# Position bias of an attention and experts kernel: second layer in plain fp32 on four column strips, first layer on four row strips

### Which function is being tuned?

```python
B, H, S, D = q.shape                                  # 4, 8, 576, 64
scores = scale * np.matmul(q, k.transpose(0, 1, 3, 2))
pos = np.arange(S)
rel = (pos[:, None] - pos[None, :]).astype(np.float32)
psi_rel = np.log1p(np.abs(rel))
psi_i = np.log1p(np.maximum(pos[:, None].astype(np.float32), 1.0))
x = (psi_rel / psi_i)[..., None]
h = np.maximum(x @ w1 + b1, 0.0)                      # 32 hidden values
bias = h @ w2                                         # 8 heads
scores = scores + bias.transpose(2, 0, 1)[None, :, :, :]
```

### What does the change do?

The bias block is rewritten; `attention` changes only in how it loads a bias tile.

- The unit of work is a step `s` of 8192 positions, 41 of them (`STEPS_A`), in order of memory: 16 chunks of 512 positions, four on the 128 table rows' four strips of 32 rows, times four groups inside a strip.
- First layer: four matmuls per step of 512 columns in bf16, each on its own strip of 32 rows of `w1s` and of `x_buf` (128 x 512), two for each PSUM tile `hid`. `p` = 2s and 2s + 1 are the two PSUM tiles of a step.
- ScalarE takes the relu of tile 2s, VectorE of tile 2s + 1; each is read once and written as fp32 (`hid_sb`).
- Second layer: four plain fp32 matmuls per step, weights w2 (128 x 32) in each of the four column strips, hidden values streaming in 512 columns, results on 32 partitions each of `res`.
- `res` is moved to `out_sb` (ring of four) by ScalarE in two steps of three, by VectorE in the third, and SP stores every step with one DMA (rows of 512 floats; 64 partitions in the last step).
- The bound, the scaling and the fp16 splits are gone from VectorE's first chain, the zero fills from POOL. The loop of SP issues the load of step s + 2, then the store of step s - 2. The tiles of head 0 are loaded in between, the fifth at the end of the block behind the wait for the last store.
- `bias_rows` is now [8, 576 x 576]; a bias tile is 128 rows of 576 floats as before, the fifth takes two DMAs of 64 rows.

```diff
+                def load(s):
+                    when(sp, hid_made, 2 * (s - X_RING) + 2)
+                    sp.dma_start(x_buf[s % X_RING][:], table[s]).then_inc(x_in[s % X_RING], 16)
+                def store(s):
+                    move_wait(sp, s)
...
+                    sp.dma_start(chunks[first:first + parts // HEADS], out_sb[s % OUT_RING][0:parts]
+                                 ).then_inc(stored[s % OUT_RING], 16)
...
+                for s in range(STEPS_A + 2):
+                    if X_RING <= s + 2 < STEPS_A:
+                        load(s + 2)
+                    if s >= 2:
+                        store(s - 2)
+                    t, ready = divmod(s, STEPS_A_TILE)
+                    if ready == 5 and 0 < t <= TAIL_TILE:
+                        wait_stored(STEPS_A_TILE * t)
+                        load_bias_tile(sp, ak, bias_flat, 0, t - 1)
+                wait_stored(STEPS_A)
+                load_bias_tile(sp, ak, bias_flat, 0, TAIL_TILE)
...
-                    if e == 0:
-                        pe.wait_ge(x_in[r], 16 * q + 16)
-                    when(pe, lo_made, 2 * (3 * q + r) + e - 2)
+                    if e == 0:
+                        pe.wait_ge(x_in[s % X_RING], 16 * (s // X_RING + 1))
+                    if p >= 3:
+                        pe.wait_ge(relu_made[(p - 3) % 2], (p - 3) // 2 + 1)
                     for half in range(2):
-                        last = pe.matmul(hid[b][:, at], w1s[:, :, :],
+                        rows = slice(TABLE_ROWS * (2 * e + half), TABLE_ROWS * (2 * e + half + 1))
+                        last = pe.matmul(hid[p % 3][:, half], w1s[rows, :], x_buf[s % X_RING][rows, :],
                                          start=True, stop=True)
...
-                    for quad in range(QUADS // 2):
...
-                        pe.matmul(out, hid_hi[b][:, rows], w2h[:], start=True, stop=False)
-                        pe.matmul(out, hid_hi[b][:, rows], w2l[:], start=False, stop=False)
-                        last = pe.matmul(out, hid_lo[b][:, rows], w2h[:], start=False, stop=True)
+                    if s >= 2:
+                        move_wait(pe, s - 2)
+                    for e in range(2):
+                        pe.wait_ge(relu_made[e], s + 1)
+                    for c in range(GROUPS):
+                        last = pe.matmul(res[s % 2][TABLE_ROWS * c:TABLE_ROWS * (c + 1), :], w2s,
+                                         hid_sb[(2 * s + c // 2) % HID_RING][:, c % 2], start=True, stop=True)
                     last.then_inc(res_made, 1)
...
+                    act.activation(hid_sb[2 * s % HID_RING][:], hid[2 * s % 3][:], ACT.Relu).then_inc(relu_made[0], 1)
...
+                    act.activation(out_sb[s % OUT_RING][:], res[s % 2][:], ACT.Copy, scale=-8.0).then_inc(moved[0], 1)
...
+                    dve.tensor_scalar(hid_sb[(2 * s + 1) % HID_RING][:], hid[(2 * s + 1) % 3][:], 0.0, None,
+                                      ALU.max).then_inc(relu_made[1], 1)
```

347 lines of the change are left out of this document (114 added, 233 removed).

### Where does the old version spend its time?

The page is one execution under the profiler, slowest core; times in us unless marked ns, Lnnn a source line. Parts: engine busy times, 40 slices in busy tenths (PEclk is TensorE's granted clock), DMA queues, the critical chain, the costliest instruction groups (busy, mean ns, idle before and its releaser), DMA issues. The chain is left out here.

```text
span 922.9 us, 19026 instructions
## 1 busy us (share of the span) xinstructions
PE 827.8 (90%) x6708; PEld 705.4 (76%) x6708; DVE 605.9 (66%) x1018; ACT 441.9 (48%) x884; POOL 222.5 (24%) x134
## 2 busy tenths in 40 slices
PE   1989969989989989977999999999999999997876
PEld 0555549989989989967999989989999999973234
DVE  7899959999999999967664445445345453445123
ACT  1999959888878888864322111121121121133113
POOL 6011117664655655420031102003003000000000
PEclk9999989999999999988999999999999999997986
DMA  5344467653553553254344004004012006670799
GB/s 192 119 153 153 153 200 263 213 175 115 209 183 113 201 196 105 79 143 153 138 101 103 1 1 102 0 6 96 0 41 61 0 0 206 248 273 1 257 359 318
DMA packets 69412, 125.34 MB, mean 136 GB/s; under 512 B 9712, under 2 KB 38016, under 8 KB 67328
## 3 DMA queue, kind: packets, MB, share of 16 engines
q1 hardware_dynamic: 59872, 105.91, 36.4%
q0 software_dynamic: 2304, 9.44, 2.9%
q10 hardware_dynamic: 7200, 9.51, 2.9%
HBM read 98.81 MB, written 26.10 MB: 135 GB/s over the span
## 5 line engine op out<-in xcount | busy, mean ns | idle before, releaser
L1046 ACT ACTIVATE g_hi<-g 128x384 fp32r<-128x384 f32 x96 | 50.4, 525 | 300.5 <-DVE g L1001 300.5
L997 DVE TENSOR_SCALAR neg<-h,alpha 128x384 f32<-128x384 f32 x96 | 59.3, 618 | 179.9 <-PE h L961 179.5
L961 PE MATMUL h<-x_hi,w_in_hi 128*128 128x384 f32 x384 | 129.6, 338 | 6.6 <-DVE w_in_lo L1014 6.6
L961 PE MATMUL h<-x_hi,w_in_lo 128*128 128x384 f32 x384 | 129.5, 337 | 0.0
L961 PE MATMUL h<-x_lo,w_in_hi 128*128 128x384 f32 x384 | 129.4, 337 | 0.0
L727 DVE CUSTOM_DVE_ANT_0 prob<-scores,bias_h 128x576 f32<-128x576 f32 x144 | 107.8, 749 | 17.8 <-PE scores L660 17.6
L774 ACT ACTIVATE prob<-prob,nmax 128x576 f32<-128x576 f32 x144 | 110.9, 770 | 7.7 <-DVE nmax L727 7.6
L975 PE MATMUL y<-w_out_hi,g_hi 128*128 128x512 f32 x288 | 112.6, 391 | 0.7 <-DVE g_lo L1007 0.7
L975 PE MATMUL y<-w_out_lo,g_hi 128*128 128x512 f32 x288 | 112.6, 391 | 0.0
L975 PE MATMUL y<-w_out_hi,g_lo 128*128 128x512 f32 x288 | 112.4, 390 | 0.0
L670 PE MATMUL turned<-consts,prob 128*128 128x128 f32 x576 | 86.7, 273 | 23.5 <-DVE pt_lo L744 23.5
(11 more groups left out here) (155 smaller groups left out, 1768.8 us busy)
## 6 DMA issues: line engine op xcount, KB each, us to landing
expert_weights<-moe_w_dram SPq DMA_DIRECT2D x24, 1024.0 KB, 7.4
qk_raw<-qk_dram SPq DMA_DIRECT2D x16, 1184.0 KB, 6.8
bias_h<-bias_rows SPq DMA_DIRECT2D x40, 288.0 KB, 3.2
bias_rows<-x_raw POOLq DMA_DIRECT2D x12, 768.0 KB, 4.7
x_raw<-x_parts SPq DMA_DIRECT2D x24, 384.0 KB, 5.9
expert_weights<-moe_w_dram SPq DMA_DIRECT2D x16, 512.0 KB, 9.0
x_buf<-table_dram SPq DMA_DIRECT2D x41, 128.0 KB, 2.3
v_raw<-v_dram SPq DMA_DIRECT2D x16, 320.0 KB, 5.4
```

The source lines that it names most:

```text
L961: last = pe.matmul(h[f % 3][:, 0:MLP_CHUNK], w[:, f, kt, :], x[:, kt, :], start=kt == 0 and x is x_hi and w is in_hi, stop=kt == d_tiles - ...
L997: dve.tensor_scalar(neg[f % 2][:], bank, 0.0, alpha[:, f:f + 1], ALU.min, ALU.mult).then_inc(neg_made, 1)
```

### What were the times without the change?

| what | us |
|---|---|
| median of three runs | 923.63 |
| span of the profiled execution | 922.9 |
| first matmul of `position_bias` | 16.86 |
| first VectorE step on hidden values | 21.00 |
| last ScalarE move of the bias | 129.94 |
| first matmul of `attention` | 135.94 |

### What was expected?

Reading each hidden value twice was taken to set 2.67 us a bank; with 1.75 us a step, `attention` starts at 88.5, not 135.9: 47.4 off the 922.9 span gives 875.5, plus 0.7 makes 876.2 us, range 867 to 894.

### Faster or slower?

Faster: a run takes 3.8% less time than it did.

The changed kernel takes 889.0 us (median of four runs, 887.1 to 896.0) against 925.6 for the kernel before in the same comparison (four runs, 922.9 to 929.0): a ratio of 0.962 with an interval of 0.9575 to 0.9664. The profiled execution has a span of 885.3 us; before it was 922.9. The four executions of the changed kernel have spans of 885.3, 886.6, 887.6 and 894.2, so the profiled one is the shortest of them. The forecast was 876.2 with a range of 867 to 894.

What follows compares the result with a forecast made beforehand.

Steps and rivals of the forecast that it cites:

- The DMA loop: Bias block, three steps from one tile's landing to another's: 5.36 us, 1.79 a step; 5.15, 1.72, with overlapping row strips.
- the landing: Table-tile load in the bias block, from issue to landing behind 256 KB of store: 2.7 us, against 2.3 before.
- The issue of the store: SP's issue of a step's store, ahead of the table load in the bias block: 0.4 us.
- the sum with strips side by side: Bias block's three-step way through DMA if first-layer row strips overlap: 5.15 us, 1.72 a step.
- The rival of slow landings: Table tiles in the bias block land in 3.7 us: 2.1 us a step, 889 us, chance 0.18.
- The start: Bias block's beginning: PE starts at about 6.5, fifth table tile lands at about 15.4, step 2's second layer at 16.0.
- The end: Bias block's tail: last move ends at 84.2, then store landing, two loads and barrier; `attention` starts at 88.5, not 135.94.
- The bound by engines: Steady part of the bias block, engine loop with overlapping row strips: 1.56 us a step, the lower bound.
- the forecast's own loop over three steps: Bias block, VectorE, PE, ScalarE, PE and back to VectorE: 5.10 us, or 4.68 with row strips side by side.
- the cases at 1.2 GHz: PE's clock stays low in the bias block: 909 us with strips side by side (0.05), 944 in a row (0.04).
- the slow case of the prediction: PE at 1.2 GHz in the bias block, row strips one behind the other: 3.5 us a step, 944, chance 0.04.
- The rest: Everything from the start of `attention` on: as long as before, SP's extra issue per head taken at nothing.

### Why was the prediction right, and where it was off?

The time fell inside the range, 12.8 us above the figure. By its own steps:

**Which loop decides, and how long it is.** The DMA loop decides, as the larger of the two that the prediction summed, and its members are those it named. Its size was off: 5.96 us for three steps, not 5.15 to 5.36, so 1.98 a step and not 1.75. The term that failed is the landing, taken as 2.7: it was 3.27 in the loop shown. The issue of the store, taken as 0.4, cost 0.59 to the next instruction. Together that is 0.76 of the 0.81 by which the loop is longer than the sum with strips side by side; the pair took 0.31 to the second layer in place of 0.22, and small members were shorter. The loop shown has a long landing: with the median of 3.0 it would be 5.69, or 1.90 a step. Most of what the average of 1.98 has above that are the two steps at the slow clock behind the stall (2.41 and 2.19) and one of 3.18, from 40.66 to 43.84, behind the first load of a bias tile; the prediction had neither in its steps. Over 38 steps 1.98 in place of 1.75 is 8.7 us. The rival of slow landings, 2.1 a step and 889 us, is what the sum gives with a landing of 3.7; a step of 1.98 lies two thirds of the way to it from 1.75. It was named with the right mechanism and thought less likely. That the measured time equals its 889 is luck: its steps would have been 13 us slower than forecast and not 8.7, and the start, the end and what lies outside the span make up the difference.

**The start.** PE at 5.2 against 6.5, since VectorE's chain started at 2.67; that gain is worth nothing, for the stall on the fifth tile ends at 16.82 and not at 15.4. Step 2's second layer is at 17.36 against 16.0. A low clock there was only allowed for in the range.

**The end.** From the last move's end, 94.33, to `attention` 5.1 us; forecast 4.3. The landing of the last store took it, 3.0 us from issue to the next load, and the two loads 1.2 in place of 0.7.

**Engines.** VectorE's relu 1.22 (1.23 forecast), ScalarE's 1.02, its move 0.60: right. The second layer with 1.06 to its end (1.03) and the next form 0.99 after its start: right. Row strips overlap, a pair ends after 0.39 (0.38 forecast for that case, 0.59 for the other), as the run on all 128 rows proves. The bound by engines was forecast as 1.56. With a ring that takes DMA out the steps are 1.62, and the forecast's own loop over three steps is 4.84 there in place of 4.68, with 0.42 from the pairs to the second layer and not 0.22. Loops over two steps that I had not followed are as long.

**The clock.** It is 1.00 at 40 to 80 us, with idle times of PE of up to 1.5 us; the cases at 1.2 GHz didn't come. The Trainium skill, same page as above, section "A second HAM failure mode: psum-queue depth-cycling", tells of clocks that swing with short gaps; this trace doesn't agree, with 1.00 in both windows. Two other runs do. Behind PE's stall of 1.84 us in the run with stores on GpSimd's queue, and behind one of 1.47 (to 24.13) in the run with late inputs, the clock is at the low level:

```profile
44.00:48.00 4.00, 4.00 (x22) 0.51 (x20) 1.23 (x1) 1.51 (x2) 0.53 (x1) 0.50 0.29 98
```

```profile
24.00:29.00 5.00, 4.87 (x26) 0.67 (x26) 1.82 (x2) 1.02 (x1) 0.00 (x0) 0.50 0.38 104
```

In the changed kernel a stall of the same 1.47 us (to 43.52) left it at 1.00. So the length of a single stall doesn't settle it, and the slow case of the prediction may have been nearer than this one trace says. The other low windows stand behind idle times of 4.67 us and 11.10.

**The rest.** 785.9 us behind `attention`'s start against 787.0: unchanged, as forecast. Outside the span lie 1.8 us in the profiled execution (887.1 to 885.3), and that one is the fastest of the four, 1.9 below their median; the forecast had 0.7 for both together.

The difference in sum: start 1.4, steps 8.7, end 0.8, rest -1.1, outside the span 3.0, which makes 12.8.

### What carries over to other kernels?

When an engine bound falls away, follow every loop that passes through a DMA wait, sum it member by member, and divide by the steps that its buffers span. Price the landing in it for the queue, the traffic and the tile form that will be there, not for those of before: here a landing and a store's issue that took 0.8 us longer than priced made up most of 9 us. One number in the loop's distance (s + 3 for s + 2) then gave back 8 us, and a deeper ring 11. And compare versions by several executions: a single span of each would have hidden most of the 6.6 us that the later fifth tile gave. Bulk loads that the next block needs hold up whatever stands behind them on the same queue, loads and stores alike; moving them only moved the hole (4.67 us at the start, 11.10 in the middle), while tiles loaded ahead of them covered it for the loads, and the stores behind them still waited.

### What I had not expected of the hardware

- The issue of the same kind of load costs SP 0.33 us when only loads pass (stores on another queue), 0.59 when it alternates with stores of 128 rows, which cost 0.55.
- The 3.3 MB of inputs in one queue held the next tile for 11.1 us of PE's time in the middle, where traffic was already there, and 4.67 at the start.
- Four row-strip matmuls of 512 columns and the change to the fp32 group behind them take 0.40 us together, against 0.97 for four on all rows.
- The clock in the experts block, 700 us after the change, is high or low from one profiled execution to another: 379 or 631 ns for the same matmul, 16.6 to 22.5 us for the group, so gains of a few microseconds early in a program can seem to vanish there in a single trace.
- Behind stalls of PE of 1.47 and 1.84 us the clock was low in two runs, and behind one of 1.47 us it stayed high in another.
